# Linear-attention start-up of a fused kernel: the first pair's norms from the two-head layout, beta by wide products, q behind k, spare banks for the second pair

## The chip, the cores and the metric

One core of a Trainium2 chip runs the whole program. The metric is the device time of one execution in microseconds (us). The kernel before has a median of 1048.08 us over 3 runs (1047.95 to 1048.33).

## The reference, cut to what matters

Three stages follow each other: a recurrent attention with a delta rule, and two feed-forward layers on its output.

```python
B, H, S, D = 4, 8, 768, 48
k_n = k / (np.linalg.norm(k, axis=-1, keepdims=True) + 1e-06)
for t in range(S):                       # state: (B, H, D, D)
    y[:, :, t] = einsum('bhd,bhde->bhe', q[:, :, t], state)
    v_old = einsum('bhde,bhd->bhe', state, k_n[:, :, t])
    state += beta[:, :, t] * einsum('bhd,bhe->bhde', k_n[:, :, t], v[:, :, t] - v_old)
x = y.transpose(0, 2, 1, 3).reshape(3072, 384)
m = (x @ w_a) * (x @ w_b) @ w_out        # d_ff 1536
h = m @ w_in                             # d_ff 2048
out = (relu(h) - alpha * relu(-h)) @ w_out2
```

## The kernel before, in words

The sequence of 768 tokens is cut into 12 chunks of 64 tokens; two chunks make a pair (128 tokens), and there are 6 pairs. For each pair the attention is worked out in chunked form: k and q are loaded with tokens on the partitions (`k_tok`, `q_tok`) and turned round by TensorE (PE in the profile), gram products k·k and k·q are formed per head, a unit lower triangular matrix per head is inverted by a long serial chain on VectorE (DVE; the solver, `IN`, `ROW` 1 to 34, `XT`), and then a chain `H1` to `H4`, `HS`, `HY` per chunk gives the new state and the output. The two feed-forward layers then run on tiles of 512 tokens (one pair of all 4 batches), in weights split into a high and a low part, three products for each (lines 470 to 472). While tile i of the feed-forward layers runs, the attention of pair i+1 runs beside it. Only pair 0 has nothing to hide behind. This first stretch, up to the first product of line 470, and what of pair 1 is prepared in it, is what the change touches.

One hand-written list `seq` sets the order. Each engine's program walks the same list and emits its share of each step, so a step's place in the list is its place on every engine that takes part. SyncE (SP) walks it too and issues most loads; it is a queue, so a load behind a waiting one waits too. The steps of the first stretch are:

- `LK p j`: loads `k_raw` of chunk j of pair p in the layout with one head per half (6 DMAs each); `LTK p b`, `LTQ p b`: load `k_tok`, `q_tok` of batch b (192 KB each, in rows of 48 numbers).
- `BP`, `B`: beta and alpha are brought onto the partitions by PE, and copied by ScalarE (ACT). `SQ`, `KS`, `KN`, `KI`: squares on ACT, sums on VectorE, root on ACT, reciprocal and product into beta on VectorE.
- `TRK b`, `TRQ b`: four transposes on PE, then copies by ACT into `kq0` (batches 0 and 1) or `kz0` (2 and 3). `GK c hf`: gram products of k with k; VectorE multiplies them by beta into `gs`. `DG0`: diagonal blocks copied to `dgc` by ACT and VectorE. `IN`: VectorE turns them into `blk`; the solver starts.
- `GQ`: products of k with q. `GC`: ACT copies a part of them. `TR 1 g`: the same transposes for pair 1, eight steps. `GG c g`: gram products of pair 1 (chunks 2 and 3, two steps each), into the banks `att[0]`, `att[1]` which ACT empties.
- `F`: a product of a constant tile `warm` whose result nobody reads. `PT`: masks for the first pair's k·q products. `GM`: the beta product into pair 1's grams. `WL`, `WS`, `WT`: weights loaded, split and stored. `XL`, `XS`: output rows moved into `x_raw`, and split for line 470.

`full` and `free` are the pairs of semaphores of the two `att` banks; `solve` counts solver steps, `k_ld[p]` the loads of `k_raw`.

## Time and profile before

| | |
|---|---|
| median of 3 runs | 1048.08 us |
| profiled execution, its own time | 1048.36 us |
| its span, first to last instruction | 1046.6 us |
| PE busy | 97% of the span |
| VectorE, ScalarE, GpSimd busy | 55%, 39%, 11% |
| first product of line 470 | 84.66 us after the span's start |

Times inside the trace count from the start of the span. The profiled execution's own time is 1.8 us longer than its span. An engine's busy share over the whole span says little about the first 85 us, where all engines wait for one another; there the timeline of each engine and the chain of waits are read.

### The profile page before, as it was taken

What the parts mean: (1) busy time and instruction counts of PE and PEld (TensorE: products, weight loads), DVE (VectorE), ACT (ScalarE), POOL (GpSimd) and SP (SyncE); (2) the same over time, 40 slices, a digit from 0 to 9 for tenths busy, and PEclk for the clock granted to TensorE, in tenths of its full rate; (3) what the DMA queues carried; (4) which work ended last, traced back from release to release, by engine and by line L of the source; (5) the groups of instructions that cost most, each with busy time, mean ns of one, the idle gap of its engine ahead of it and who ended that gap; (6) DMA issues with size and microseconds to landing.
All of it is one profiled execution on the core that took longest, in us unless ns stands there. A gap on an engine that the chain in (4) does not pass through costs nothing.

```text
span 1046.6 us, 24293 instructions
## 1 busy us (share of the span) xinstructions
PE 1020.3 (97%) x10240; PEld 853.1 (82%) x10240; DVE 570.5 (55%) x888; ACT 407.4 (39%) x774; POOL 113.5 (11%) x111
## 2 busy tenths in 40 slices
PE   6789999999999999999999999999999999999998
PEld 4557888898887888787889788889888888888898
DVE  5975876544687343496445477544368643322333
ACT  4425335564313344422434332435432334312433
POOL 4013663441000000000001000001000000000000
PEclk9899999999999999999999999999999999999999
DMA  9627998778875556696457596556556446766562
GB/s 159 127 64 224 305 325 265 240 247 277 223 228 168 164 166 218 182 251 185 147 159 233 157 249 208 154 167 205 173 177 194 144 150 185 224 194 195 182 191 81
DMA packets 191739, 203.82 MB, mean 195 GB/s; under 512 B 109392, under 2 KB 139168, under 8 KB 191632
## 3 DMA queue, kind: packets, MB, share of 16 engines
q1 hardware_dynamic: 188000, 200.73, 64.7%
q8 instruction: 82, 1.34, 0.6%
q0 software_dynamic: 576, 0.93, 0.5%
q10 hardware_dynamic: 3056, 0.61, 0.3%
q14 instruction: 25, 0.20, 0.1%
HBM read 166.04 MB, written 31.46 MB: 189 GB/s over the span
## 4 chain that ended last, share of the span: by engine, by line
PE 93%; ACT 3%; DVE 1%; issue 1%; DMA 1%; ACTq 0%; SPq 0%; DVEq 0%
PE bank L470 28%; PE bank L472 27%; PE bank L471 27%; PE bank L555 2%; PE bank L499 1%; PE bank L653 1%; PE bank L574 1%; PE bank L602 1%; PE bank L605 1%; PE bank L618 1%; PE bank L599 1%; ACT kz L770 1%; PE bank L647 1%; PE bank L650 1%; PE bank L563 1%
## 5 line engine op out<-in xcount | busy, mean ns | idle before, releaser
L877 ACT CAST g_hi<-g_sb 128x512 fp32r<-128x512 f32 x168 | 104.2, 620 | 249.2 <-DVE g_sb L1139 158.0
L470 PE MATMUL bank<-x_hi,w_two 128*128 128x512 f32 x432 | 171.2, 396 | 1.1 <-DVE x_lo L1128 1.1
L1144 DVE SCALAR_TENSOR_TENSOR g_sb<-f_sb,neg_alpha,e_sb 128x512 f32<-128x512 f32 x96 | 73.5, 766 | 177.7 <-ACT f_sb L874 177.0
L472 PE MATMUL bank<-x_hi,w_two 128*128 128x512 f32 x432 | 168.5, 390 | 0.0
L471 PE MATMUL bank<-x_lo,w_two 128*128 128x512 f32 x432 | 168.5, 390 | 0.0
L1150 DVE TENSOR_TENSOR g_lo<-g_sb,g_hi 128x512 fp32r<-128x512 f32 x168 | 121.0, 720 | 79.4 <-ACT g_hi L877 79.1
L472 PE MATMUL bank<-w_two,g_lo 128*128 128x384 f32 x384 | 129.2, 337 | 0.0
L470 PE MATMUL bank<-w_two,g_hi 128*128 128x384 f32 x384 | 129.1, 336 | 0.0
L471 PE MATMUL bank<-w_two,g_hi 128*128 128x384 f32 x384 | 128.8, 335 | 0.0
L1139 DVE TENSOR_TENSOR g_sb<-e_sb,bank 128x512 f32<-128x512 f32 x72 | 49.4, 686 | 140.8 <-PE bank L472 140.5
L470 PE MATMUL bank<-m_hi,w_two 128*128 128x512 f32 x288 | 118.1, 410 | 0.1
L471 PE MATMUL bank<-m_lo,w_two 128*128 128x512 f32 x288 | 113.6, 394 | 0.0
L472 PE MATMUL bank<-m_hi,w_two 128*128 128x512 f32 x288 | 113.2, 393 | 0.0
L873 ACT ACTIVATE e_sb<-bank 128x512 f32<-128x512 f32 x96 | 57.4, 598 | 132.5 <-PE bank L472 132.4
L866 ACT COPY e_sb<-bank 128x512 f32<-128x512 f32 x72 | 42.4, 588 | 149.0 <-PE bank L472 148.9
L470 PEld LDWEIGHTS bank<-x_hi,w_two 128*128 128x128 f32 x432 | 81.1, 188 | 19.1 <-issue 2.9
L472 PEld LDWEIGHTS bank<-x_hi,w_two 128*128 128x128 f32 x432 | 81.1, 188 | 17.2
L471 PEld LDWEIGHTS bank<-x_lo,w_two 128*128 128x128 f32 x432 | 81.2, 188 | 15.9
L1212 POOL TENSOR_TENSOR w_two<-w_ring,w_two 128x384 fp32r<-128x384 f32 x68 | 79.6, 1187 | 92.5 <-ACT w_two L853 92.4
L470 PE MATMUL bank<-g_hi,w_two 128*128 128x512 f32 x216 | 85.8, 397 | 0.3 <-DVE g_lo L1150 0.3
L471 PE MATMUL bank<-g_lo,w_two 128*128 128x512 f32 x216 | 84.3, 390 | 0.0
L472 PE MATMUL bank<-g_hi,w_two 128*128 128x512 f32 x216 | 84.2, 390 | 0.0
(143 smaller groups left out, 1536.5 us busy)
## 6 DMA issues: line engine op xcount, KB each, us to landing
w_two<-split_scratch SPq DMA_DIRECT2D x340, 384.0 KB, 3.5
split_scratch<-w_two SPq DMA_DIRECT2D x68, 384.0 KB, 4.3
w_ring<-in_moe_w_out_dram SPq DMA_DIRECT2D x28, 192.0 KB, 4.0
k_tok<-in_k_dram SPq DMA_DIRECT2D x24, 192.0 KB, 4.8
q_tok<-in_q_dram SPq DMA_DIRECT2D x24, 192.0 KB, 4.7
out_dram<-o_sb SPq DMA_DIRECT2D x24, 192.0 KB, 3.5
w_ring<-in_moe_w_in_dram SPq DMA_DIRECT2D x16, 192.0 KB, 3.9
x_raw<-y_sb SPq DMA_DIRECT2D x30, 96.0 KB, 2.4
```

The source lines that it names most:

```text
L470: pe.matmul(dst, lhs_hi, rhs_hi, start=start, stop=False)
L471: pe.matmul(dst, lhs_hi, rhs_lo, start=False, stop=False)
L472: return pe.matmul(dst, lhs_lo, rhs_hi, start=False, stop=stop)
L499: mm = pe.transpose(bk[:, j, i], src[:, 2 * g + j].rearrange("p h t -> p (h t)"), ident[:])
L555: mm = pe.matmul(bk[hf][tok(hf, h), 2 * T * j:2 * T * (j + 1)].rearrange("p (i t) -> p i t", t=T), kt(p, hf, w, e, rows), both, start=True ...
L866: act.copy(e_sb[:, f % 2], h_bank[0][:, :]).then_inc(e_ok, 1)
L873: act.activation(e_sb[:, f % 2], h_bank[f % 2][:, :], ACT.Relu).then_inc(e_ok, 1)
L877: act.copy(g_hi[:, j % GR], g_sb[:, j % GR]).then_inc(gh_ok, 1)
L1139: dve.tensor_tensor(g_sb[:, j % GR], e_sb[:, f % 2], h_bank[1][:, :], ALU.mult).then_inc(g_ok, 1)
L1144: dve.scalar_tensor_tensor(g_sb[:, j % GR], f_sb[:, f % 2], neg_alpha[:, f:f + 1], e_sb[:, f % 2], ALU.mult, ALU.add).then_inc(g_ok, 1)
L1150: dve.tensor_tensor(g_lo[:, s], g_sb[:, s], g_hi[:, s].bitcast(F32), ALU.subtract).then_inc(gl_ok, 1)
L1212: pool.tensor_tensor(w_lo[:, r], w_raw[:, r], w_hi[:, r].bitcast(F32), ALU.subtract).then_inc(lo_ok, 1)
```

## The change

- The first pair's norms come from `k_tok`, the layout with both heads, which is loaded for the transposes anyway. VectorE squares and sums each batch (`KS0`, 4 steps), 12 small PE products with slices of the identity bring the sums into the other layout (`KP`), and ACT takes the root out of that bank.
- `k_raw` of pair 0 is no longer loaded first, but behind pair 1's `q_tok`, just ahead of `k_raw` of pair 1; the step `HS` of chunk 0 waits for it.
- `k_tok` is loaded first: batches 0, 2, 3 by SP, batch 1 by ACT. The `q_tok` loads of pair 0 wait until the last `k_tok` transpose has been made.
- beta comes in 12 small loads (2 by ACT, 10 by GpSimd) and 18 PE products in place of 96, in two steps; only the first two chunks' beta is needed for the first pair.
- `TRK 3` is copied by VectorE and not by ACT.
- `GG` of chunk 3 writes to two spare banks, `bank[0]` and `bank[2]`.
- Of the 57 `F` products ahead of the first `H2` 18 are left; the last 6 of these wait for the solver's late steps.
- Clearing of `su` goes from VectorE to GpSimd, clearing of two banks is left out. The `PT`, `KS`, `KN`, `KI` and `GM` steps between the chain steps of chunks 0 and 1 are put at other places.

```diff
-        seq = [("LK", 0, 0)] + [("LTK", 0, b) for b in range(B)] + [("LTQ", 0, b) for b in range(B)]
-        seq += [("BP",)] + [("F", 0)] * 8 + flat(norms(0)[:2]) + [("B",)] + flat(norms(0)[2:])
-        seq += [("TRK", 0)] + [("F", 0)] * 3 + [("TRK", 1)] + [("F", 0)] * 3 + [("GK", 0, 0), ("GK", 1, 0)]
-        seq += [("TRK", 2), ("TRK", 3)] + [("F", 0)] * 3 + [("DG0", 0), ("GK", 0, 1), ("GK", 1, 1), ("DG0", 1), ("IN", 0)]
+        seq = [("LTK", 0, b) for b in range(B)] + [("LTQ", 0, b) for b in range(B)]
+        seq += [("F", 3)] * 4 + [("BP", 0), ("KS0", 0), ("KS0", 1), ("TRK", 0), ("TRK", 1), ("TRK", 2), ("GK", 0, 0)]
+        seq += [("KS0", 2), ("KS0", 3), ("TRK", 3), ("KP",), ("KN", 0), ("KI", 0), ("GK", 1, 0), ("GK", 0, 1), ("GK", 1, 1)]
+        seq += [("GE", 0, 0), ("GE", 1, 0), ("DG0", 0), ("GE", 0, 1), ("GE", 1, 1), ("DG0", 1), ("IN", 0)]
         seq += [("LTK", 1, b) for b in range(B)] + [("LTQ", 1, b) for b in range(B)]
-        seq += [("LK", 1, 0), ("LK", 1, 1)] + [("WL", n) for n in range(RG)] + [("VS", 0), ("VS", 1)]
+        seq += [("LK", p, j) for p in range(2) for j in range(2)] + [("WL", n) for n in range(RG)] + [("VS", 0), ("VS", 1)]
-        seq += [("TRQ", b) for b in range(B)] + [("GQ", 0), ("GQ", 1), ("GC",)]
+        seq += [("TRQ", b) for b in range(B)] + [("GQ", 0), ("GQ", 1), ("GC",), ("BP", 1)]
         for g in TR_ORDER:
-            seq += [("TR", 1, g)] + [("F", 0)] * (2 * (g >= 4))
+            seq += [("TR", 1, g)] + [("F", 3)] * (2 * (g >= 4))
         for g in range(2):
             for c in (2, 3):
-                seq += [("GG", c, g)] + [("F", 0)] * (2 if (c, g) == (3, 1) else 6)
+                seq += [("GG", c, g)]
         seq += [("SQ", 2)]
...
-        seq += [("XT", 0)] + [("F", R16 + 14)] * 4 + [("F", ROWS)] * 8
+        seq += [("XT", 0)] + [("F", 0, R16 + 14)] * 4 + [("F", 0, ROWS)] * 2
-        seq += [("PT", 0, 0), ("PT", 0, 1)]
-        beside0 = {(0, "H2"): [("KS", 2), ("SQ", 3)], (0, "H4"): [("KS", 3), ("KN", 1)], (0, "HS"): [("KI", 1), ("LV", 2)],
-                   (0, "HY"): [("XL", 0, 0, T)], (1, "H1"): [("PT", 1, 0), ("PT", 1, 1), ("WS", 0)], (1, "H2"): [("WS", 1)],
-                   (1, "H3"): [("WS", 2)], (1, "H4"): [("GM", 2), ("GM", 3), ("WS", 3), ("WT", 0), ("WT", 1)]}
+        seq += [("PT", 0, 0, 0), ("PT", 0, 1, 0)]
+        beside0 = {(0, "H2"): [("PT", 0, 1, 1)], (0, "H3"): [("KS", 2), ("SQ", 3)], (0, "HS"): [("LV", 2)],
+                   (0, "HY"): [("XL", 0, 0, T)], (1, "H1"): [("PT", 1, 0, 0), ("WS", 0)], (1, "H2"): [("PT", 1, 1, 0), ("WS", 1)],
+                   (1, "H3"): [("PT", 1, 1, 1), ("WS", 2)], (1, "H4"): [("KS", 3), ("KN", 1), ("WS", 3), ("WT", 0), ("WT", 1)],
+                   (1, "HY"): [("KI", 1), ("GM", 2)], (1, "HS"): [("GM", 3)]}
...
+                    if (kind, p, b) == ("LTQ", 0, 0):
+
+                        sp.wait_ge(*is_full(1, "TRK", 3))
...
+                elif kind == "KP":
+
+                    pe.wait_ge(ks0_ok, B)
+                    for c in range(2):
+                        for h in range(2):
+                            pe.matmul(kn_bank[tok(0, h), c * U:c * U + UH], ident[:, c * T:c * T + T], ksum_tok[:, units(0), h],
+                                      start=True, stop=True)
+                            for i in range(2):
+                                mm = pe.matmul(kn_bank[quad(2 * (1 - h) + 1 - i), c * U + UH:c * U + U],
+                                               ident[:, c * T + SB * i:c * T + SB * i + SB], ksum_tok[:, units(1), h],
+                                               start=True, stop=True)
+                    mm.then_inc(kp_full, 1)
...
-            for h in range(2):
-                act.dma_start(beta_rows[:, :, HALVES[h]], beta.rearrange("b (u two) (c t) -> two (b u) c t", two=2, t=T)[h]
-                              ).then_inc(beta_ld, 16)
-            load_k(act, 0, 1)
+            load_beta(act, 0, 2, b0_ld)
+            load_tok(act, "LTK", 0, 1)
...
+                if kind == "KS0":
+                    b = st[1]
+                    dve.wait_ge(kt_ld[b], 16)
+                    x = k_tok[:, UQ * b:UQ * b + UQ, :, 0:D]
+                    dve.tensor_tensor(squares0(b), x, x, ALU.mult).then_inc(sq0_ok, 1)
+                    dve.wait_ge(sq0_ok, b + 1)
+                    dve.tensor_reduce(ksum_tok[:, UQ * b:UQ * b + UQ], squares0(b), AX.X, ALU.add).then_inc(ks0_ok, 1)
```

How the change stands in the instruction order is shown at three places. The first is SP's queue at its start, before and after; `LK` gives rows on `k_raw`, `LTK` and `LTQ` rows on `k_tok` and `q_tok`.

```order
1 L382 DMA k_raw<-in_k_dram 64x8x48
2 L382 DMA k_raw<-in_k_dram 32x8x48 x2
3 L382 DMA k_raw<-in_k_dram 64x8x48
4 L382 DMA k_raw<-in_k_dram 32x8x48 x2
5 L403 DMA k_tok<-in_k_dram 128x8x48 x4
6 L403 DMA q_tok<-in_q_dram 128x8x48 x4
7 L403 DMA k_tok<-in_k_dram 128x8x48 x4
8 L403 DMA q_tok<-in_q_dram 128x8x48 x4
```

```order
1 L391 DMA k_tok<-in_k_dram 128x8x48 x3
2 L391 DMA q_tok<-in_q_dram 128x8x48 x4
3 L391 DMA k_tok<-in_k_dram 128x8x48 x4
4 L391 DMA q_tok<-in_q_dram 128x8x48 x4
5 L404 DMA k_raw<-in_k_dram 64x8x48
6 L404 DMA k_raw<-in_k_dram 32x8x48 x2
```

The six `k_raw` issues ahead of the first `k_tok` are gone, and behind the last `q_tok` stand 24 `k_raw` issues in place of 12, all ahead of the first weights.

The second place is VectorE from its start to the first product with beta, before and after.

```order
6 L988 TENSOR_REDUCE ksum<-k_sq 128x16 [waits sq_ok]
7 L988 TENSOR_REDUCE ksum<-w_sb 128x16 [waits sq_ok]
8 L994 TENSOR_SCALAR knorm<-knorm 128x32 [waits kn_ok]
9 L997 RECIPROCAL kinv<-knorm 128x32 [waits n_ok]
10 L1001 TENSOR_TENSOR beta_all<-beta_all,kinv 128x32 [waits ki_ok,free0]
11 L1003 TENSOR_TENSOR beta_all<-beta_all,kinv 128x32 [waits ki_ok]
12 L1049 TENSOR_TENSOR gs_0<-bank,beta_all 128x512 [waits ki_ok,gk_full]
```

```order
4 L1054 TENSOR_TENSOR k_sq<-k_tok 128x384 [waits kt_ld0]
5 L1056 TENSOR_REDUCE ksum_tok<-k_sq 128x8 [waits sq0_ok]
10 L1054 TENSOR_TENSOR w_sb<-k_tok 128x384 [waits kt_ld3]
11 L1056 TENSOR_REDUCE ksum_tok<-w_sb 128x8 [waits sq0_ok]
12 L1061 COPY kz<-bank 128x8x32 [waits full1]
13 L1061 COPY kz<-bank 128x8x32
14 L1075 TENSOR_SCALAR knorm<-knorm 128x32 [waits kn_ok]
18 L1135 TENSOR_TENSOR gs_0<-bank,beta_all 128x512 [waits ki_ok,gk_full]
```

In place of two sums there are four squares, four sums (rows 6 to 9 are like 4 and 5) and two copies ahead of the norms.

The third place is PE at the end of the last `GG` step and the first chain steps, before and after (numbers left out).

```order
L555 MATMUL bank<-kz 64x128 x2
L563 MATMUL bank<-warm 128x512 x14
L599 MATMUL bank<-r_sb,xt 32x48 x32
L563 MATMUL bank<-warm 128x512 x3
L602 MATMUL bank<-w_sb,gs_0 32x48 x32
```

```order
L614 MATMUL bank<-kz 64x128 x2
L625 MATMUL bank<-warm 128x512 x6
L661 MATMUL bank<-r_sb,xt 32x48 x32
L625 MATMUL bank<-warm 128x512 x3
L664 MATMUL bank<-w_sb,gs_0 32x48 x32
```

Fourteen `F` products between the last gram product and `H2` have become six; the 18 that stood between the `GG` steps are gone.

## Rows read from the trace of the kernel before

**Rows 1.** The page: PE's busy tenths in 40 slices of the span.

```profile
PE   6789999999999999999999999999999999999998
```

**Rows 2.** Stretches: us, then busy PE, PEld, DVE, ACT, POOL, PEclk, DMA share, GB/s.

```profile
22.41:51.70 29.29, 20.95 (x323) 14.92 (x324) 28.09 (x40) 15.71 (x39) 3.80 (x5) 0.83 0.72 136
54.81:84.66 29.85, 24.08 (x783) 15.00 (x783) 19.65 (x35) 6.34 (x13) 5.66 (x7) 1.00 0.29 68
84.66:1046.60 961.94, 956.08 (x8760) 810.36 (x8760) 509.06 (x788) 374.23 (x698) 93.64 (x74) 1.00 0.66 202
```

**Rows 3.** VectorE's timeline: start, us, operation, and idle time before it with its releaser.

```profile
11.04 0.94 DVE L988 TENSOR_REDUCE ksum<-w_sb 128x16 f32<-128x768 f32 x1
12.28 0.18 DVE L994 TENSOR_SCALAR knorm<-knorm 128x32 f32<-128x32 f32 x1 [0.30 <-ACT knorm L752]
...
13.18 0.19 DVE L1003 TENSOR_TENSOR beta_all<-beta_all,kinv 128x32 f32<-128x32 f32 x1
15.31 0.69 DVE L1049 TENSOR_TENSOR gs<-bank,beta_all 128x512 f32<-128x512 f32 x1 [1.94 <-PE bank L516]
...
20.89 1.24 DVE L1058 COPY dgc<-gs 32x256 f32<-32x256 f32 x4
22.41 1.97 DVE L920 STREAM_TRANSPOSE blk<-dgc 128x1024 f32<-128x1024 f32 x1 [0.28 <-ACT dgc L791]
...
74.81 2.34 DVE L1013 TENSOR_TENSOR gs<-gs,beta_all 128x1024 f32<-128x1024 f32 x2
...
79.39 0.55 DVE L1118 TENSOR_TENSOR state<-state,bank 128x384 f32<-128x384 f32 x1 [0.91 <-PE bank L618]
79.86 1.11 DVE L1123 TENSOR_TENSOR su<-su,bank 48x384 f32<-48x384 f32 x2
```

**Rows 4.** The chain of waits: start, us, what the chain passes through.

```profile
18.05 2.10 PE bank L516 x64
...
23.07 0.64 PE bank L508 x4
...
26.36 3.04 PE bank L528 x101
29.40 2.83 issue
...
54.88 0.81 PE bank L599 x64
...
69.21 0.48 DVE w_sb L1085
...
83.82 0.70 DVE x_lo L1128
```

**Rows 5.** ScalarE's timeline: the last `GG` step's first copy, and `SQ 2`.

```profile
51.77 0.37 ACT L808 COPY gs<-bank 128x256 f32<-128x256 f32 x1 [1.27 <-PE bank L555]
...
53.48 0.84 ACT L742 ACTIVATE k_sq<-k_raw 128x768 f32<-128x768 f32 x1
```

**Rows 6.** SP's timeline: start and length of groups of DMA issues.

```profile
8.78 5.50 SPq L403 DMA_DIRECT2D q_tok<-in_q_dram  x4
...
28.72 8.26 SPq L382 DMA_DIRECT2D k_raw<-in_k_dram  x12
```

**Rows 7.** Line 382 from 28 to 38 us: ns of an issue, min/median/max.

```profile
L382 SPq DMA_DIRECT2D k_raw<-in_k_dram x12: 450/602/1268, 28.7 to 36.5; - x12
...
DMA to landing us min/median/max: 2.2/2.5/3.6
```

**Rows 8.** Two more stretches, columns as in rows 2.

```profile
4.54:11.00 6.46, 6.46 (x201) 3.86 (x201) 1.62 (x2) 3.19 (x6) 0.73 (x4) 1.00 1.31 188
26.00:35.00 9.00, 5.81 (x136) 5.37 (x136) 8.62 (x15) 1.72 (x4) 0.00 (x0) 0.50 0.88 129
```

**Rows 9.** PE's timeline: `F` products early and late.

```profile
7.43 3.59 PE L563 MATMUL bank<-warm 128*128 128x512 bf16 x8
...
51.68 3.19 PE L563 MATMUL bank<-warm 128*128 128x512 bf16 x14
```

More of the change, by code:

```diff
@@ L185, in build, with squares0 @@
         LOW = (slice(0, D), slice(T, T + D))
-        def squares(c):
-            return w_sb[:].rearrange("p f w d -> p (f w) d") if c == 1 else k_sq[:]
+        def squares0(b):
+            x = w_sb[:].rearrange("p f w d -> p (f w) d") if b >= 2 else k_sq[:]
+            return x[:, H * (b % 2):H * (b % 2) + H].rearrange("p (u h) d -> p u h d", h=2)
         def chained(hf):
@@ L378, in x_rows, with load_tok, load_beta @@
                                 yv[T * y_half(h) + e:T * y_half(h) + e + n, :, h // 2, lo:hi]).then_inc(loaded, 16)
+        def load_tok(queue, kind, p, b):
+            dst, src, s = (k_tok, k, kt_ld[b]) if kind == "LTK" else (q_tok, q, qt_ld[b])
+            queue.dma_start(dst[:].rearrange("p w h t -> p (w h) t")[:, H * b:H * b + H, 0:D],
+                            src.rearrange("b h s d -> b s h d")[b, p * P:(p + 1) * P]).then_inc(s, 16)
+        def load_beta(queue, lo, hi, loaded):
+            for c in range(lo, hi):
+                part = (c + 6) // 8
+                r = U * (c - (0, 2, 10)[part])
+                queue.dma_start(beta_rows[r:r + U, part].rearrange("u (two t) -> u two t", two=2),
+                                beta.rearrange("b (u two) (c t) -> c (b u) two t", two=2, t=T)[c]).then_inc(loaded, 16)
         def load_k(queue, p, j):
@@ L531, in _ @@
                 elif kind == "BP":
+                    g = st[1]
                     pe.wait_ge(consts, 1)
[L533 to L542 removed]
+                    if g:
+                        pe.wait_ge(b1_ld, 16 * (C - 2))
+                    else:
+                        pe.wait_ge(b0_ld, 32)
+                    for part, lo, n in ((1, 2, 8), (2, 10, 2)) if g else ((0, 0, 2),):
+                        bk = (spare[0] if g else b0_bank)[:, U * lo:U * lo + U * n].rearrange("p (c u) -> p c u", u=U)
+                        for hf in range(2):
+                            one = ident[0:U * n, 0:U * n].rearrange("p (c u) -> p c u", u=U)[:, :, units(hf)]
+                            for i in range(4 if hf else 2):
+                                mm = pe.matmul(bk[quad(3 - i) if hf else HALVES[i], :, units(hf)],
+                                               beta_rows[0:U * n, part, quad(i) if hf else HALVES[i]], one, start=True, stop=True)
+                    if g:
+                        pe.wait_ge(al_ld, 16)
+                        mm = pe.transpose(spare[0][:, C * U:C * U + NF2], alpha_rows[:], ident[0:NF2, 0:NF2])
+                    mm.then_inc(b_full, 1)
                 elif kind == "GG":
@@ L548, in _ @@
                         pe.wait_ge(*is_free(i % 2, "TR", p, 4 + i))
[L549 removed]
+                    if c == 3:
+                        if g == 0:
+                            pe.wait_ge(b_ok, 2)
+                        else:
+                            pe.wait_ge(sp_free, 2)
+                        bk, filled = spare, (sp_full, sp_full)
+                    else:
+                        bk, filled = in_banks(*st), full
                     for j in range(UQ):
@@ L1009, in _ @@
                     c = st[1]
-                    for hf in range(2):
-                        dve.wait_ge(*is_free(hf, "GG", c, 1))
+                    if c == 3:
+                        dve.wait_ge(sp_free, 4)
+                    else:
+                        for hf in range(2):
+                            dve.wait_ge(*is_free(hf, "GG", c, 1))
                     dve.wait_ge(ki_ok, 6)
@@ L1017, in _ @@
                     dve.wait_ge(consts, MASKS)
-                    for hf in range(2):
-                        dve.wait_ge(*is_free(hf, "GG", c, 1))
+                    if c == 3:
+                        dve.wait_ge(sp_free, 4)
+                    else:
+                        for hf in range(2):
+                            dve.wait_ge(*is_free(hf, "GG", c, 1))
                     dve.tensor_tensor(pt(c)[:], pt(c)[:], upper[:, 0].unsqueeze(1).to_broadcast([P, UH, T]), ALU.mult)
```

141 lines of the change are left out of this document (80 added, 61 removed).

## The prediction

> **What bounds the kernel now.** I read the page first. PE is nearly full in every slice but the first three or so [rows 1]. The busy time by stretch says the same in numbers: from the first product of line 470 at 84.66 us to the end PE is busy 956.08 of 961.94 us [rows 2]. So the kernel is a start-up of 84.66 us and a body that is bound by PE, and the body's work is untouched by the diff. Whatever moves the first product of line 470 moves the end by the same amount. The forecast is therefore about one moment.
>
> For the start-up I read the timelines of VectorE, ACT and SP, and then the chain of waits. Three pieces follow each other. First, k has to arrive, be turned round and be multiplied with itself, and the norms have to be folded in; then VectorE can start its solver, at 22.41 us [rows 3]. Second, the solver runs from 22.41 to 51.70 us, and VectorE is busy 28.09 of these 29.29 us [rows 2]: nothing in it can be pressed. Third, the chain `H2` to line 470 takes 29.85 us [rows 2].
>
> But the chain of waits does not pass through the solver. It passes through PE and ACT: k's products, the q transposes, a hole of 2.83 us at 29.40 in which PE waits for nothing that the profile shows, pair 1's transposes and grams, and then 14 `F` products of 3.19 us [rows 9], behind which `H2` stands at 54.88 us [rows 4]. The solver's result was there at 51.70 [rows 2]. So the solver has 3.1 us of slack, and the first gain has to come from PE's and ACT's path, not from the solver. (`H2` also starts at 54.81 by the windows; the difference is how the overlap of neighbours is drawn.)
>
> **Part 1: how much earlier the solver starts.** Before, `k_raw` comes first, is squared on ACT and summed; the last sum ends at 11.98, the norm arithmetic starts at 12.28, and VectorE then waits 1.94 us for a gram product [rows 3]. After, `k_tok` heads the queues. DMA moved 188 GB/s between 4.54 and 11 us [rows 8]; 786 KB at that rate is 4.2 us, and with the first issue at about 0.8 and some 2 us to a first landing (the least landing time of a `k_raw` piece is 2.2 [rows 7]) I take batch 0 at 5.2 and batch 3 at 7 us. VectorE then does four squares and four sums. A sum over 768 numbers is 0.94 us [rows 3]; half of that with a fixed part is about 0.55, a square I take at the same 0.55, so four pairs are 4.6 us with gaps: done at 9.8. PE's 12 small products, 24 records of 0.033 as line 516's [rows 4], 0.8, and the root, 0.3, give 11.0; the norm arithmetic takes 1.1 (before: 12.28 to 13.37): 12.1.
>
> From there VectorE has two products with beta (0.69 each), one set of diagonal copies (1.24), two more products, and then ACT's last diagonal copies: from 20.89 to 22.41 before, 1.5 [rows 3]. That is 12.1 + 1.4 + 1.3 + 1.4 + 1.5 = 17.7 if no gram product is late. PE has to do three of the four after the norms' products; 64 records of line 516 (two steps) take 2.10 us [rows 4], so three take 3.2, done at about 14.2, before the last is asked for at 15.6.
>
> That is at PE's full clock. PE starts slow: eight `F` products at 7.43 take 3.59 us, 0.45 each, while fourteen at 51.68 take 3.19, 0.23 each [rows 9]. The granted clock column shows 1.00 for the former stretch too [rows 8], but by their lengths they ran at 1.2 GHz and the later ones at 2.4. If the gram steps run at the lower level, at up to twice 1.05 us, the first one delays the last k transpose by 1 us and the last gram comes at 17.1: the solver starts at 19.5. I take 18.5, nearer to neither end, since PE is less busy in this stretch than before. **Gain 3.9 us, from 2.9 to 4.7.** A batch 3 landing 1 us late costs under 1 us, since VectorE is busy with the others' sums.
>
> **Part 2: does PE's and ACT's path get out of the way?** q for pair 0 is now issued at about 10.5 us and not at 8.78, taking 5.5 us as before [rows 6], so the last batch lands at 18 to 20 us. Transposes and copies of it end near 21.5; `GQ` starts there and not at 26.36, takes 3.9 us at the low clock (3.04 for 101 of its 128 records [rows 4]), and pair 1's transposes follow at about 27 after the copies and beta's second half. They need pair 1's q, issued from about 21 to 27 (somewhat more than 5.5 us for four, with V's loads beside them), landed by 31. ACT's copies end near 33.5. Then the grams. Before, a `GG` step costs ACT 1.27 us of waiting for PE and 1.71 of copies (53.48 − 51.77 [rows 5]), in turn, as both share two banks. With four banks PE's part hides, and four steps take 1.2 + 4 × 1.71 = 8 us: ACT ends at 41.5 and not at 53.48. With another hole of 2.83 us it is 44.3. The solver ends at 18.5 + 29.29 = 47.8, so the path has 3.5 to 6 us of slack and `H2` stands behind the solver and six `F` products, of which four were released 5 us earlier and two fit beside the last transpose (`blk`'s takes 1.97 us [rows 3]). **Gain 3.1 us**: the 54.81 − 51.70 by which PE came after the solver.
>
> **Part 3: the chain.** After `H1` of chunk 1 VectorE did three `PT` operations ahead of `w_sb`; now it does one, and `w_sb` starts when PE is done, near 68.25 by the old times and not near 69.15 [rows 4]: **gain 0.9**. The two that are moved lie beside PE's `H2` and `H4`. On the other side, masks of chunk 0 end 1.4 us behind the solver, and `w_sb` of chunk 0 is ready for VectorE 0.95 us behind it: **loss 0.4**. `KI` (1.1) and `GM` (2.34) now stand behind the last `y_sb`. Before, VectorE ended the chunk's work at 80.97 with 0.91 us of rest in it [rows 3]; 80.97 + 1.1 + 2.34 − 0.91 gives 83.5, and `x_lo` was asked for at 83.82 [rows 4]. This is hidden by 0.3 us, and what is above that costs.
>
> `SQ 2` is the wait that takes a new place. On ACT it stands behind the grams and ahead of `H2`'s `w_sb`, and it needs pair 1's `k_raw`, now behind 24 issues in place of 12. Twelve took 8.26 us, 0.69 each [rows 6]; from 27 us 24 take 16.5, end at 43.5 and land by 47, and `SQ 2` ends at 47.9, before PE's first `H2` is done at 48.6. As `v_raw` loads share the first half I put **0.4 us** on it. The 9 weight loads go out by 49 and are first needed near 58: nothing. GpSimd's ten small beta loads and its `su` clearing end near 14 us and are needed at 26 and 51: nothing. V's loads now wait for the first `GQ`, near 23.5, and land by 36, needed at 45.5: nothing.
>
> **The sum.** 3.9 + 3.1 + 0.9 − 0.4 − 0.4 = 7.1 us off the profiled execution's own 1048.36 gives 1041.3; the median of the runs is 0.28 lower, so 1041.0. From the bounds of part 1 (2.9 to 4.7) and 0 to 1.5 for the two losses its own range is 1039.6 to 1042.9.
>
> **The rivals.**
>
> *PE's clock.* 39 of the 57 `F` products go. Before, PE did next to nothing from the end of its transposes at 23.7 to `GQ` at 26.36 [rows 4], and the granted clock stood at 0.50 from 26 to 35 [rows 8], 1.2 GHz; it was back at 1.00 for the chain [rows 2]. After, PE rests more from 14 to 31 us, has no `F` between the grams, and might enter `H2` at the lower level. Then three `F` of 0.45 in place of 0.23 us cost 0.66 per step and the step's products some 0.4; three such steps until the clock is back give 2.5 to 3 us: 1043.8. Against it: the eight transposes and grams are dense work at the low level, and six `F` stand ahead. The Trainium skill, page "TensorE: Matmul & The Clock Gate", section on HAM oscillation, says that gaps in PE's work re-throttle it and each burst starts cold; by that rule the removed fillers count against this change. The fall behind PE's rest in this trace agrees. Chance 0.2.
>
> *PE's and ACT's path still holds `H2`.* q lands late, or a hole like the 2.83 us comes twice. It decides when ACT's last gram copy passes 48.5 us, 4 to 7 us later than worked out. At 50.5 `H2` loses 2.5 us: 1043.5. Chance 0.1.
>
> *The solver gains less*, because `k_tok` lands near 9 or the sums take 0.9 each: the start is 20.5, the time 1043. Chance 0.1.
>
> *Slower: SP's queue.* Issues of `k_raw` took up to 1.268 us [rows 7]. At that price 24 take 30.4, end at 57.5 and land at 60; `SQ 2` then holds `w_sb`, and `H3` starts at 61.5 and not at 56.49: 5 us later than before, less 0.9: about 1052. It decides at some 0.95 us per issue, where the loads land at the old time. The median of 0.602 [rows 7] speaks against it. Chance 0.04.
>
> *It does not do what it says*: PE's old slack is refilled by several small waits, 1046 to 1048. Chance 0.04.
>
> **How the numbers follow.** The forecast has 0.52. The range 1038.8 to 1045.0 leaves out the last two rivals and the tails. A measurement of this kernel tells 0.2%, 2.1 us, from no change. Faster by more than that is everything below 1046: 0.89; within: 0.06; slower: 0.05.
>
> **What the profile after would show.** The solver's first `blk` transpose near 18.5 us (right from 17.7 to 19.5). The last gram copy of ACT near 42, and `H2` directly behind the `xt` transpose near 47.8. `SQ 2` without a DMA wait past 48. The first product of line 470 near 77.5, and from there 962 us to the end. If the granted clock at 48 us is 0.50, it is the first rival; if `H2` comes long behind `xt`, the second; if the body grows, my first step is wrong.

## The result and the profile after

The changed kernel takes 1044.95 us (median of 20 runs, 1042.35 to 1048.62), the kernel before 1048.37 us (20 runs, 1046.61 to 1051.12). The ratio is 0.9969, 95% interval 0.996 to 0.9978: 3.3 us faster (2.3 to 4.2), where 7.1 were forecast. The sign was right, and the time lies just inside the range (1045.0 was its end), but more than half of the gain is missing. The profiled execution took 1043.81 us, span 1042.1.

The stretches of the changed kernel (us, busy PE, PEld, DVE, ACT, POOL, PEclk, DMA share, GB/s): the solver, from `H2` to the body (the first product of line 470, here line 496), and the body.

```profile
19.54:48.88 29.34, 21.19 (x333) 16.43 (x335) 28.14 (x40) 18.45 (x47) 9.32 (x14) 0.69 1.07 177
49.51:80.33 30.82, 22.49 (x772) 15.23 (x783) 21.38 (x37) 6.33 (x13) 6.21 (x8) 0.98 0.32 75
80.33:1042.10 961.77, 956.12 (x8760) 810.72 (x8760) 510.56 (x788) 374.15 (x698) 93.71 (x74) 1.00 0.67 202
```

Beside [rows 2] the solver is as long as it was (29.34 against 29.29) and so is the body (961.77 against 961.94). What stands between `H2` and the body has grown from 29.85 to 30.82 us. The solver starts 2.87 us earlier, where 3.9 were forecast.

VectorE's timeline, as in [rows 3]:

```profile
3.96 0.56 DVE L1054 TENSOR_TENSOR k_sq<-k_tok 128x384 f32<-128x384 f32 x1 [1.35 <-DMA k_tok<-in_k_dram]
...
7.36 0.56 DVE L1054 TENSOR_TENSOR k_sq<-k_tok 128x384 f32<-128x384 f32 x1 [2.25 <-DMA k_tok<-in_k_dram]
...
13.14 0.18 DVE L1075 TENSOR_SCALAR knorm<-knorm 128x32 f32<-128x32 f32 x1 [0.99 <-ACT knorm L821]
...
19.54 1.96 DVE L988 STREAM_TRANSPOSE blk<-dgc 128x1024 f32<-128x1024 f32 x1 [0.53 <-ACT dgc L860]
```

The squares and sums cost 0.56 and 0.55 us, as forecast, but the second batch of k, which ScalarE issues behind beta's small load, is waited for 2.25 us, and the norm arithmetic starts at 13.14 and not at 12.1. From there 6.4 us pass to the solver, as forecast.

The chain of waits, of the changed kernel, around `H2` (line 661) and in `HY` (lines 714 and 717) of chunk 0, as in [rows 4]:

```profile
47.16 2.34 PE bank L625 x5
49.51 1.43 PE bank L661 x64
...
54.75 0.55 issue
...
58.16 0.36 PE bank L717 x7
58.53 1.37 issue
59.90 0.93 PE bank L717 x25
...
80.33 0.47 PE bank L496
```

then the stretch around `H2` with its granted clock (the sixth figure behind the comma, the counts in brackets left out), ScalarE's timeline as in [rows 5], and SP's issues as in [rows 6]:

```profile
44.50:50.60 6.10, 3.96 (x76) 2.06 (x74) 5.54 (x5) 2.93 (x8) 2.91 (x2) 0.50 0.87 243
```

```profile
40.13 0.37 ACT L880 COPY gs<-bank 128x256 f32<-128x256 f32 x1 [1.27 <-PE bank L614]
...
45.97 0.74 ACT L885 COPY kz<-bank 64x256 f32<-64x256 f32 x2
46.73 0.84 ACT L804 ACTIVATE k_sq<-k_raw 128x768 f32<-128x768 f32 x1
```

```profile
24.17 17.32 SPq L404 DMA_DIRECT2D k_raw<-in_k_dram  x24
```

TensorE's clock is at its lower level from 44.5 to 50.6 us: five `F` products take 2.34 us and `H2` 1.43, against 0.81 before [rows 4]. In `HY` TensorE stands still for 1.37 us after 7 of 32 products, and waits for nothing that the profile shows. It is the same kind of row as the 2.83 us at 29.40 in the kernel before [rows 4]. ScalarE's copies no longer wait for TensorE between the gram steps, and `SQ 2` follows them without a DMA wait: 24 issues took 17.32 us, 0.72 each.

### The profile page after: what moved, and what is told of

The parts are those of the page before. It is cut to its first block, busy times and chain, and to the rows that moved or that the text cites. A ratio compares the mean times of both kernels' runs of the same rounds, so it can differ in the third digit from the quotient of the medians.

```text
span 1042.1 us, 24009 instructions
## 1 busy us (share of the span) xinstructions
PE 1013.3 (97%) x10057; PEld 852.1 (82%) x10069; DVE 572.6 (55%) x893; ACT 405.5 (39%) x772; POOL 120.0 (12%) x122
## 3 DMA queue, kind: packets, MB, share of 16 engines
q8 instruction: 81, 1.33, 0.5%
## 4 chain that ended last, share of the span: by engine, by line
PE 92%; DVE 4%; issue 1%; ACT 1%; DMA 1%; SPq 0%; ACTq 0%; DVEq 0%
PE bank L496 28%; PE bank L498 27%; PE bank L497 27%; PE bank L614 2%; PE bank L717 1%; PE bank L636 1%; PE bank L661 1%; PE bank L667 1%; PE bank L664 1%; PE bank L682 1%; PE bank L525 1%; PE bank L711 1%; PE bank L714 1%; DVE prod L1038 0%; ACT kz L839 0%
```

## The experiments

In all of them the computation is whole. "Holes" are the rows "issue" above 0.6 us between TensorE's own products; the 0.33 to 0.56 us rows at the hand-overs to VectorE stand in every run, and a row "issue" of 1.8 us at the solver's last transpose, where the chain has one, is VectorE's transpose itself. Solver starts, holes and clocks are those of one profiled execution per kernel; the times are medians of all its runs, and the ratios are to the kernel before in the same round, with their 95% interval.

**1. The same kernel once more.** Only a line end is added.

> The changed kernel once more, for a second trace. Forecast line 470's successor was to start at 77.5 us, the first trace has it at 80.33. If the difference is fixed by the program (late start of the solver, PE at 1.2 GHz ahead of H2, a hole of 1.37 us in HY of chunk 0), all three stand in this trace again: solver 19.3 to 19.9, H2 about 0.6 us behind the xt transpose, a hole of 1 to 1.5 us after some 7 of the 32 records of line 717. If it is chance of one execution, at least one of the three is gone and the first product of the body lies more than 1 us elsewhere. Ratio to the kernel before 0.996 to 0.998 by both.

1044.87 us (10 runs, 1042.12 to 1048.51), 0.9969 (0.9954 to 0.9984). The solver starts at 20.20, the holes are 1.41 us after 44 of `H4`'s 64 products (line 667) and 0.86 us at the place in `HY` seen above, and `H2` runs at full clock (0.88 us). So the place of a hole is fixed, its size is not (the first run had none in `H4`), and the clock at `H2` differs between executions. A hole can also cost more than its length. The chain of this run has, in `H4` and in `HS` (line 682):

```profile
53.62 0.70 PE bank L667 x44
54.31 1.41 issue
...
58.14 1.39 PE bank L682 x64
```

`HS` took 0.94 us in the first run, and takes 1.39 here, at a granted clock of 0.60; in start (experiment 5), with a hole of 1.40 us at the same place, it takes 1.52 at 0.55. fillshift and warmonly have a hole there too and keep 0.94.

**2. TensorE kept busy between the second pair's grams**, and the same with products of one column (`Z`):

```diff
-                seq += [("GG", c, g)]
+                seq += [("GG", c, g)] + [("F", 3)] * (8 if (c, g) == (3, 1) else 3)
```

> Adds 3 F products behind each of the first three GG steps and 8 behind the last; nothing else. Theory clock: PE stays at 2.4 GHz from 34 us on, the six F ahead of H2 take 0.23 us each, H2 starts right behind xt (0.6 us earlier against xt than in the changed kernel's first trace) and its 64 records take 0.8 and not 1.43 us: 1.2 us faster than the changed kernel. Theory no clock effect on time (the slow F and H2 are hidden by VectorE): within 0.3 us of it. Also, 17 more F are 34 more records on PE, so a hole that hangs on the count of PE's instructions moves 34 records earlier against the program, from record 7 of line 717 to the end of line 714; one that hangs on the moment stays.

> The 17 added products of the kernel fill, but one column wide and not 512: the same number of PE instructions at the same places, next to no activity. Their results are not used. Theory count (fill gained because it moved PE's holes by 34 records off the chain H1 to HY): no hole over 0.6 us in the chain, granted clock 0.50 at H2 as in the first trace, time within 0.5 us of fill's 1042.0 plus some 0.8 for the clock: 1042.0 to 1042.8, with as narrow a spread as fill's (2 us). Theory activity (fill gained because PE was kept busy and at 2.4 GHz): holes or slow records as in the changed kernel, 1044 to 1045, spread of 5 us or more.

fill: 1041.98 us (5 runs, 1041.11 to 1043.27), 0.9945 (0.9931 to 0.9959). fill1col: 1042.44 us (5 runs), 0.995 (0.9938 to 0.9962). Both lost the holes of the chain, and fill's median is 3.0 us below the changed kernel's, where 1.2 had been expected of the clock alone. `H2` takes 0.88 us in both: fill1col had been expected at the half clock. fill's chain of waits has line 717 whole, in 1.03 us:

```profile
50.99 0.88 PE bank L664 x61
...
53.06 0.88 PE bank L667 x61
54.01 0.55 issue
...
56.77 0.65 PE bank L714 x32
57.42 1.03 PE bank L717 x32
```

Since products of one column do it nearly as well, it is not TensorE's work that closes the holes. That left their number: each product is two records, a weight load and a product.

**3. Only the number of records changed.** `Z` products of one column go into TensorE's waits for q, 65 + 45 in pad110; fillshift is fill with 65 + 46 of them; pad17, pad9 and pad64 have 17, 9 and 40 + 24.

```diff
-        seq += [("TRQ", b) for b in range(B)] + [("GQ", 0), ("GQ", 1), ("GC",), ("BP", 1)]
+        seq += [("TRQ", 0), ("TRQ", 1)] + [("Z",)] * 65 + [("TRQ", 2), ("TRQ", 3)] + [("Z",)] * 45
+        seq += [("GQ", 0), ("GQ", 1), ("GC",), ("BP", 1)]
...
+                elif kind == "Z":
+                    pe.matmul(bank[2][0:SB, 0:1], warm[:, 0:SB], warm[:, 0:1], start=True, stop=True)
```

> 110 products of one column (220 more PE records) where PE waits for q: 65 ahead of TRQ 2, 45 ahead of GQ. Their results are not used. Theory instruction count: PE's hole stands at a fixed count of PE instructions (about 1657 records in the changed kernel, 1661 in the kernel before, where it fell on a wait), so it moves 220 records earlier in the program, into PE's rest between H4 and HS of chunk 0, and the 1.37 us hole in line 717 is gone; the added products cost at most 0.5 us on a path with slack: 0.9 to 1.4 us faster. Theory moment (the hole belongs to the time or to that code): the hole stays in line 717, time the same or up to 0.5 us slower.

> The kernel fill plus 111 products of one column where PE waits for q, so that 256 PE records are added in all against the changed kernel. Their results are not used. Theory count with a period of 256 instructions: the holes stand where they stood in the changed kernel, after 44 of the 64 records of line 667 (H4) and 7 of the 32 of line 717 (HY), and the time is back at 1043.5 to 1045. Theory activity: fillers keep PE busy, no hole, 1041.5 to 1042.5.

> The changed kernel, with 17 products of one column (34 records of TensorE: product and weight load) put in front of the third transpose of q, where TensorE waits for q; nothing is added near chunk 0's H2. Nothing of the computation is left out; the 17 results are not used. These are as many records as the kernel fill added (1041.98 us), so the 256-record boundaries stand where they stood there. (a) The count of records decides: the two holes of the chunk 0 chain (after 44 records of the H4 line and after 7 of the HY line) are gone from the chain of waits, H2 still runs at half clock (1.43 us against 0.88), so 1041.8 to 1043.3 us. (b) What fill gained came from TensorE being kept busy between the gram products: then this run stays at 1044.5 to 1045.5 us with its holes.

> The changed kernel with 9 products of one column in the waits for q, which puts the boundaries at 35 of 64 in H4 and at the end of HY's first line, between the places that cost (44 and 7 of the second line) and those that didn't (27 and 22). Nothing is left out. (a) A boundary costs when TensorE has run a long way since its last wait for VectorE; 35 products are 0.48 us of it: at least one of the two holes is left, at 0.3 to 1.0 us, and 1043.8 to 1044.8 us. (b) Costs end sharply between 44 and 35: no holes, 1043.0 to 1043.8 us.

> The changed kernel with 64 products of one column (half a period of 128 products) in the waits for q. Nothing is left out. (a) The boundaries move 64 products ahead, to about 45 of 64 in H3 and about 39 of 64 in HS of chunk 0; if any boundary inside a line of the chain costs, holes of 0.8 to 1.4 us stand there and the time is 1044.3 to 1046 us. (b) Only some places cost (17 products ahead none did): no holes, 1043.0 to 1044.0 us, as pad17.

pad110: 1045.85 us (12 runs), 0.9979 (0.997 to 0.9988). Its lines are three further down, so `H4` is line 670 and `HY` lines 717 and 720; its chain of waits:

```profile
53.16 0.88 PE bank L670 x62
54.04 1.22 issue
...
58.35 0.86 PE bank L720 x25
59.21 0.95 issue
...
67.71 0.61 PE bank L670 x35
68.32 0.66 issue
```

The count moved the holes, but not off the chain: pad110's median is 0.9 us above the changed kernel, where 0.9 to 1.4 us less had been forecast, and a third hole stands in `H4` of chunk 1.

fillshift: 1046.43 us (12 runs), 0.9983 (0.9973 to 0.9993), at a mean granted clock of 1.0, with the same lines; its chain:

```profile
55.35 0.70 PE bank L670 x44
56.05 0.86 issue
...
60.77 0.36 PE bank L720 x7
61.13 1.38 issue
```

The holes moved by 18 products in each line (44 to 62, 7 to 25) when 110 were added, which is 128 − 110; with fill's 17 and 111 more, 128 in all, they are back at 44 and 7. So they come at boundaries whose period is 128 products, 256 records. (Between the hole in `H4` and the one in `HY` stand 126 products, 20 + 3 + 64 + 32 + 7; that TensorE's waits make up the rest is likely and not shown.) That fits the changed kernel's page, in its row of the queue that loads instructions, 81 packets for 1.33 MB, 16 KB each, if a record is 64 bytes:

```profile
q8 instruction: 81, 1.33, 0.5%
```

The Trainium skill, page "Advanced Engine Details and Errata", section ISA Cache, gives instructions in lines of 16 KB, 256 to a line; the period here agrees. The Trainium skill, page "Runtime: NRT & Kernel Launch", section Instruction fetch mechanics, says that the next page is fetched while the present one runs and that a crossing is mostly hidden; 0.2 to 2.83 us of TensorE's rest stood open here. The queue's count also goes with TensorE's: 82 packets in pad110 and fillshift, 82 in the kernel before and 83 with 128 products more. That TensorE waits for instructions in a hole is what all this fits; no row says so.

Not every boundary costs. pad17 (1043.62 us, 6 runs, 0.9955, 0.9943 to 0.9967) and pad9 (1042.52 us, 10 runs, 0.9953, 0.9938 to 0.9968) have none in the chain, pad64 (1045.23 us, 12 runs, 0.9974, 0.9964 to 0.9984) has one of 1.61 us after 49 products of `H3`. pad64 spoke for (a), pad9 for (b), though 0.5 us faster than (b) said, and pad17 lost its holes but came 0.3 us above what (a) allowed, with `H2` at 1.43 us. Of the counts tried (0, 2, 9, 17, 64 and 110 products ahead) 9 and 17 left the chain free, and I found no rule for it. Even 19 ahead (warm, in experiment 5) has one of 0.72 us, in chunk 1, between the `F` products ahead of `H4`.

**4. The holes of the kernel before.** The same edit in the kernel before, with 61 + 45, 44 + 44 and 64 + 64 `Z` products.

> The kernel before, with 106 products of one column (212 records) put into TensorE's waits for q, so that the 256-record boundary that stood between its H3 and H4 products of chunk 0 stands after 44 records of H4, where the changed kernel has it, and the next after 7 of HY. Nothing is left out; the added results are not used. (a) Holes at these boundaries belong to the count and not to the change: in the chain of waits holes of 0.4 to 1.4 us stand inside the lines of H4 and HY of chunk 0, and the time rises by 0.5 to 2.5 us to 1048.8 to 1050.8 us, unless the hole of 2.83 us at 29.40 us, which is moved into the gram products as well, gives some of it back. (b) The holes come with the changed code: none inside H4 and HY, and 1048.0 to 1048.7 us.

> The kernel before with 88 products of one column in TensorE's waits for q. Nothing is left out. In before106 the count stood where it stood in pad17, and neither showed holes in chunk 0; 18 products fewer put it where the changed kernel has it. (a) Holes belong to the count, whatever the kernel: at 44 of H4's 64 products and 7 of HY's second line, give or take 3, TensorE shows holes of 0.8 to 1.4 us, and its path being the one that sets the end, the time rises by 1.0 to 2.5 us to 1049.5 to 1051.5 us. (b) They come with the changed kernel's order: none inside these lines, and 1048.0 to 1049.7 us, as before106.

> The kernel before with 128 products of one column (one full period of 256 records) in TensorE's waits for q, 64 ahead of the third transpose and 64 ahead of q's gram products. Nothing is left out. before88 (1045.25 us) had no hole of TensorE in the first pair's q gram products, where before shows 2.83 us after 101 of 128 and before106 2.16 us after 123. (a) The count decides: with a full period the hole is back after 101 of 128 products at 2 to 3 us, and the time is that of before or a little above, 1047.8 to 1049.5 us. (b) The added products themselves gained in before88 what it gained, by filling rests or by the clock: no hole, and 1045 to 1046 us.

before106: 1049.66 us (12 runs), 1.0009 (0.9996 to 1.0022). before88: 1045.25 us (12 runs, 1044.84 to 1049.22), 0.9973 (0.9963 to 0.9983). before128: 1049.38 us (11 runs), 1.0004 (0.9994 to 1.0013). My two mappings of the changed kernel's count onto this one failed: no hole in `H4` or `HY` of any. But the hole of q's gram products (line 529 here), which was 2.83 us after 101 products [rows 4], went where the count says, 22 products on in before106 (after 123, 2.16 us) and back in before128, though at 1.22 us and not the 2 to 3 us expected; its chain of waits has:

```profile
28.59 3.04 PE bank L529 x101
31.62 1.22 issue
32.85 1.12 PE bank L529 x27
```

In before88 the boundary leaves these products and no hole shows. TensorE's timeline of before88 has the 14 `F` products and `H2` (line 602):

```profile
49.57 3.19 PE L564 MATMUL bank<-warm 128*128 128x512 bf16 x14
52.92 0.88 PE L602 MATMUL bank<-r_sb,xt 32*32 32x48 f32 x64 [0.15 <-issue]
```

and the solver's last transpose ends at 52.82. So without the hole TensorE's path ends with the solver and not 3.1 us behind it. That is 1.9 us for `H2` (54.81 to 52.92) and 1.1 for the solver, which ended later in this execution than in the first (51.70). The body starts at 82.51 and not at 84.66. By the ratio the kernel before gains 2.8 us (1.8 to 3.9) by 88 products whose results nobody reads. The whole change gained 3.3; and with no hole on either path, before88's 1045.25 against pad9's 1042.52 us, run beside each other, it is worth 2.7 by the medians and 2.1 by the ratios.

The 4.1 us between the medians of before88 and before128 are not all the hole's. In the profiles `H2` is 2.7 us apart (52.92 and 55.60): 1.2 is the hole, and 1.2 that q's gram products start later (27.35 and 28.59), behind 40 more `Z` products and a slower start: in before106 and before128 the second set of k's transposes takes 1.06 us, in the kernel before and before88 0.60. Experiment 5 comes back to this pace.

**5. Early start, q early, and the rests of the first 15 us.** start puts beta's small load behind the second load of k on ScalarE and beta's products behind three transposes; best1 is start with fill; warm adds two `F` products to best1, warmonly the same two to start; qearly is fill without the wait of q's loads for the last transpose of k.

```diff
-        seq += [("F", 3)] * 4 + [("BP", 0), ("KS0", 0), ("KS0", 1), ("TRK", 0), ("TRK", 1), ("TRK", 2), ("GK", 0, 0)]
+        seq += [("F", 3)] * 5 + [("KS0", 0), ("KS0", 1), ("TRK", 0), ("TRK", 1), ("F", 3), ("TRK", 2), ("BP", 0), ("GK", 0, 0)]
...
-            load_beta(act, 0, 2, b0_ld)
             load_tok(act, "LTK", 0, 1)
+            load_beta(act, 0, 2, b0_ld)
```

> ACT issues k_tok batch 1 ahead of the two beta loads, and PE makes the k transposes of batches 0 to 2 ahead of beta's products. Theory early queue: the solver started 1 us late because PE waited for a small beta load that landed at 5.78 us, and VectorE for batch 1 until 7.36; now batch 1 lands near 6.4, PE starts transposes at 4.5, the solver starts at 18.5 to 18.8: 0.8 to 1.0 us faster. Rival: the loads share the DMA engines and all four land when they did, and the path runs over PE's slow products of this stretch: solver within 0.3 us of 19.5, time the same.

> The changed kernel with two edits together: fill (3 fill products after each of the first three gram steps of the second pair, 8 after the last) and start (ScalarE issues the second load of k ahead of beta's small one; beta's products stand behind the first three transposes of k). Nothing is left out. (a) The two add up, since the one works on the solver's start and the other on what stands behind the solver: solver's block transpose at 18.0 to 18.6 us, no holes in the chunk 0 chain, and 1040.2 to 1041.2 us. (b) The earlier solver only waits longer for the products of the second pair (their last copy ends at 46.7 us, the solver at 47.3 us): 1041.6 to 1042.2 us, as fill alone.

> The kernel fill, with the loads of q no longer held until the fourth transpose of k has been done. Nothing is left out. (a) q's loads then share the DMA engines with the last loads of k: k's batches 2 and 3 and beta land later, and the solver starts 0.3 to 1.5 us later than fill's 19.56 us: 1042.3 to 1043.5 us. (b) They lie beside each other at no cost, and q's transposes start earlier, which ends the second pair's gram copies earlier but moves nothing on the chain: 1041.6 to 1042.2 us.

> The kernel best1 with a fifth fill product ahead of the first transpose of k and one more between the second and third, where TensorE rested for 0.38 and 0.22 us. Nothing is left out. In 4 of 13 profiled runs so far (best1 among them) TensorE was still at the slow pace when the fourth transposes of k came (1.11 us for four against 0.66 us), and the solver started about 2 us later. (a) The rest decides it: without it the pace rises before the products of 8 us in nearly every execution, the solver starts at 17.8 to 18.6 us, and the median falls to 1040.2 to 1041.1 us, the spread with it. (b) It is decided by something that the fill does not touch: the profiled run may be either, the median stays at 1041.1 to 1041.9 us and executions still spread over 3 us and more.

> The kernel start with the two fill products of warm (a fifth ahead of the first transpose of k, one between the second and third), and without the 17 fill products behind the gram steps of the second pair. Nothing is left out. The boundaries stand two products ahead of the changed kernel's, at 42 of 64 in H4 and 5 of HY's second line. (a) The early pace and the boundaries are separate costs: the solver starts at 18.0 to 18.8 us in nearly every execution, the two holes stay, and the time is 1043.2 to 1044.4 us with a median below start's 1044.48 us. (b) The boundary costs end sharply between 44 and 35 products, and two are enough: no holes, 1041.5 to 1043.0 us.

start: 1044.48 us (12 runs), 0.9968 (0.9957 to 0.9979); the solver starts at 18.02 in its profile, but the median hardly moved: its holes are 1.40 us in `H4` and 1.34 in `HY`. best1: 1041.34 us (6 runs: three at 1039.2 to 1040.5, three at 1042.2 to 1042.8), 0.9932 (0.9918 to 0.9946). qearly: 1042.45 us (6 runs), 0.9945 (0.9932 to 0.9957), the ratio of fill, with the solver at 22.28. What may make best1's two groups shows in the fourth set of k's transposes, four products, in TensorE's timelines of fillshift and of warm:

```profile
11.41 1.11 PE L536 MATMUL bank<-ident,k_tok 128*128 128x128 f32 x4
```

```profile
9.63 0.66 PE L535 MATMUL bank<-ident,k_tok 128*128 128x128 f32 x4
```

1.11 us is the half clock's pace (the granted clock reads 1.00 in this stretch in every run, as in [rows 8]). This late pace stood there in fillshift, twobanks, best1 and qearly, whose solvers started at 21 to 22.3 us, and not in the eight other profiles that I had of the changed kernel and its variants, with 18 to 20.3. warm fills the rests of 0.38 and 0.22 us: 1040.30 us (5 runs, 1040.05 to 1041.81), 0.9925 (0.9909 to 0.9941), solver at 18.47. warmonly: 1042.6 us (6 runs), 0.9951 (0.9937 to 0.9966), solver at 18.96, with holes of 1.41 us after 42 products of `H4` and 1.71 us after 5 of `HY`, exactly two products ahead of start's. It lies 1.9 us below start, at the same holes. Its two expectations both missed in part: the holes are (a)'s, the time is (b)'s. That the two `F` products gained it is not shown: the intervals of the ratios overlap, here and between warm and best1, and in the profiles warmonly's solver starts 0.9 us after start's. pad64's profile was at the late pace too, so a rest is not the only cause, and five and six runs are few.

**6. Parts of the change undone**, both on fill. twobanks gives chunk 3's gram products the two old banks again (and clears one bank more on VectorE at the start, so that TensorE's first product comes at 3.19 and not at 2.60 us). oldchain puts the moved steps of VectorE back in their old places.

```diff
-        beside0 = {(0, "H2"): [("PT", 0, 1, 1)], (0, "H3"): [("KS", 2), ("SQ", 3)], (0, "HS"): [("LV", 2)],
+        seq += [("PT", 0, 1, 1)]
+        beside0 = {(0, "H2"): [("KS", 2), ("SQ", 3)], (0, "H4"): [("KS", 3), ("KN", 1)], (0, "HS"): [("KI", 1), ("LV", 2)],
...
-                   (0, "HY"): [("XL", 0, 0, T)], (1, "H1"): [("PT", 1, 0, 0), ("WS", 0)], (1, "H2"): [("PT", 1, 1, 0), ("WS", 1)],
+                   (0, "HY"): [("XL", 0, 0, T)], (1, "H1"): [("PT", 1, 0, 0), ("PT", 1, 1, 0), ("PT", 1, 1, 1), ("WS", 0)],
...
```

> On the kernel fill: GG of chunk 3 goes back to the two att banks (the four spare-bank steps undone; one clearing of a bank on VectorE at its start is added, where it waits). The forecast gave the removed hold of PE's path 3.1 us. From fill's start of the grams near 39 us four steps of 2.95 end at 50.7 on PE, with 8 F behind them H2 starts near 53 and not at 49.2: 3 to 4 us slower than fill. If the spare banks are hidden by the solver (ends at 49.0), under 0.5 us.

> On the kernel fill: the PT, KS, KN, KI and GM steps between the chain steps go back to their old places (the third PT of chunk 0 ahead of H2, all three PT of chunk 1 behind H1, KS 2 behind H2, KS 3 behind H4 of chunk 0, KI ahead of HY of chunk 0, both GM behind H4 of chunk 1). Forecast: their moves are worth 0.9 - 0.4 = 0.5 us net, so this is 0.5 us slower than fill (0.3 more if the third PT now also holds w_sb of chunk 0: 0.8 to 1.2). Rival: VectorE's order there is hidden behind PE, within 0.2 us.

twobanks: 1045.89 us (12 runs), 0.9977 (0.9968 to 0.9987), 3.9 above fill. TensorE waits for ScalarE again, in its list of waits between 36 and 53 us:

```profile
PE bank L606 <- ACT kz L874: 3.3, 3, 1.1
```

and its timeline has `H2` (line 653) at 52.35 us, 1.3 us after the solver's end at 51.05, behind 14 `F` products:

```profile
49.09 3.33 PE L617 MATMUL bank<-warm 128*128 128x512 bf16 x14
52.35 0.88 PE L653 MATMUL bank<-r_sb,xt 32*32 32x48 f32 x64
```

Its `H2` comes 3.2 us after fill's (49.16): 2.2 us are the solver's start at 21.72, the late pace of experiment 5, and 1.1 the banks. So the 3.9 us between the medians are not all the banks'. And these 1.1 us stand behind 14 `F` products, of which the changed kernel has only the last 6: the 8 that fill adds take some 1.8 us here (8 at 0.23). No run has the old banks with 6 `F`, so it is open whether they would hold `H2` there. oldchain: 1043.23 us (8 runs), 0.996 (0.9945 to 0.9975), 1.2 above fill; `w_sb` of chunk 0 starts at 50.88 against fill's 50.29, and of chunk 1 behind three mask steps.

## Why the forecast fell short

**The body and the solver**: right. 961.77 and 29.34 us, unchanged.

**The banks and the path of TensorE and ScalarE**: right in mechanism. It no longer holds `H2`; with the old banks and fill's 14 `F` products it does (twobanks). ScalarE's last gram copy ends at 46.7 us, where I had 41.5, or 44.3 with a hole: the four steps took 6.6 us and not 8, but they began at 40.1, since the transposes came later than I took them. It is before the 48.5 at which I had it decide. Where I was blind was in what the 3.1 us were made of. I read the row of 2.83 us at 29.40 [rows 4], carried it as a fixed part of the old path, and allowed for one more like it on a path with slack. I did not ask whether it can come on the path without slack. before88 shows that about two of the 3.1 us were that hole in the profile; by the ratios of all runs the kernel before gained 2.8.

**The failed step** is this: in "The chain" I took the 29.85 us from `H2` to the body as given, changed only by my four terms, and in "the path gets out of the way" I had `H2` directly behind the solver. In the profiled execution the body starts at 80.33 and not at 77.5. Of these 2.8 us:
- 1.1 is the solver's end, 48.88 for 47.8, and 1.0 of it its start, 19.54 for 18.5, a term mis-sized at the edge of its range. The second batch of k landed late behind beta's load; start takes that wait away (18.02).
- 0.6 is `H2` behind half-clock `F` products (49.51 against 48.88), and 0.6 `H2` itself, 1.43 for 0.81. This was my first rival. It happened, for one step and not three, and in some executions only: `H2` took over 1 us in three of the eight profiles without products added between the grams (after, pad17, pad9), and in none of the eight with them.
- 1.4 is the hole in `HY`, which no term and no rival had.
- 0.9 of it was given back by the rest of the chain.

The other profiles bear out that the chain is what failed. From `H2` to the body, 29.75 us by my sum, it is 28.6 to 29.5 us in the seven that have no hole in chunk 0 (fill 28.61, warm 28.70, pad9 28.77, best1 29.05, fill1col 29.17, pad17 29.51, qearly 29.54), and 30.8 to 32.8 in the seven that have one (after 30.82, again 31.55, fillshift 31.56, start 32.14, warmonly 32.31, pad64 32.76, pad110 32.83). Left out are twobanks (30.46) and oldchain (30.57), which have no hole but undo parts of the change; and in pad64 the transfer into `x_raw` took 4.73 us, 2.64 in the first run. So without holes the forecast of the chain was, if anything, too long, and with them it was 1 to 3 us short.

By the ratio the gain is 3.3, though the two profiled executions differ by 4.6 (1048.36 and 1043.81), because holes and pace vary from run to run. A row of medians gives a rough worth for each: after 1044.95; without the holes, pad9 1042.52, pad17 1043.62; with `H2` at full clock in the profile too, fill 1041.98, within 1 us of my 1041.0; with k ahead of beta and two more `F` products, warm 1040.30. Each of these steps alone lies within overlapping intervals of the ratios; from the changed kernel to fill (0.996 to 0.9978 against 0.9931 to 0.9959) they do not overlap. That the measured 1044.95 still lies inside my wide range is owed to the width and not to the mechanism: my own bounds, 1039.6 to 1042.9 (by the profiled execution's time, 0.3 less by medians), missed it.

**The losses I put on `w_sb` and `SQ 2`**: `SQ 2` cost nothing, its loads landed in time. The moves of VectorE's steps are worth 1.2 us between medians of fill and oldchain, against my 0.5 (0.9 − 0.4); the intervals of the ratios overlap. `x_lo` was asked for at 79.49 and not held.

**The slower rival** (SP's queue) fell with 0.72 us per issue. "It does not do what it says" was half true: what it does is there, but the 3.1 us that I gave to TensorE's path are mostly to be had in the kernel before by a count of records, and the changed kernel's own count costs it some 2 us (pad9: 2.4 by the medians, 1.7 by the ratios).

What stays open: why a boundary after 27 products of `H4` is free and one after 44 costs, why it costs 0.9 us once and 1.4 another time and nothing in a third, and why the late pace came back in pad64.

## What to carry to other kernels

A row "issue" of TensorE in the middle of a line of equal products is a cost with a place: count the products from one such row to the next, and if they are near 128 apart (126 here), any edit that adds or removes products moves it, onto or off the path. Before you credit an edit with 2 or 3 us in a start-up, run it with a few dozen one-column products put into a wait, and do the same to the kernel before: the kernel before moved by 2.8 us in this way, the change is worth 3.3 as it stands and 2.1 to 2.7 where neither has a hole. And when fillers are removed because TensorE has slack there, look at the pace of the first products behind that slack, in more than one execution.

## What the runs showed of the hardware

- At places with a period of 256 records (128 products) TensorE rested for 0.2 to 2.83 us at some counts and not at others, at a granted clock of 1.00 as well as of 0.50. Behind a hole in `H4` the next line took 1.39 and 1.52 us in two profiles (granted clock 0.60 and 0.55), and 0.94 in others.
- A count changed by 88 products made a kernel 2.8 us faster, by 128 it made no difference (1.0004, 0.9994 to 1.0013).
- In the first 15 us TensorE's pace rose before the fourth transposes of k in most profiled runs of the changed kernel and its variants and later in five; the two differ by about 2 us in the solver's start. In the kernel before and its variants the second set of k's transposes took 0.60 us in two profiles and 1.06 in two.
- A 4.24 us landing of beta's small load, issued beside loads of k, held the products behind TensorE's first fillers until 5.92 us, for 1.43 us.
